# Loading both attention limits in one transfer, hoisting the first scores and two masks above the branch, and building each mask in three dependent steps

### What is the reference?

```python
# attention; n_sink = 4 and window = 128 are int64 scalars read at run time
scores = scale * np.matmul(q, k.transpose(0, 1, 3, 2))
is_sink = pos[None, :] < int(n_sink)
rel = pos[:, None] - pos[None, :]
keep = is_sink | ((rel >= 0) & (rel < int(window)))
scores = np.where(keep, scores, -1000000000.0)
...  # softmax over the keys
attn = np.matmul(a, v)
# experts; modality_id is int64, one per token
logits = x @ w_gate + modality_bias[modality_id]
e_idx = np.argmax(logits, axis=1)
...
out[mask] = gate_w[mask, None] * (np.maximum(x[mask] @ w1[e], 0.0) @ w2[e])
# maxout
h = np.maximum(np.maximum(x @ w1, x @ w2), x @ w3)
return h @ w_out
```

### What was edited?

- The host lays the two limits behind each other in one array, and one transfer brings them to all 128 partitions, in place of two.
- The host lays the modality numbers out as partitions by tiles, so that each partition is filled from one stretch of memory in place of 24 pieces of 8 bytes.
- TensorE does the scores of units 0 and 1 ahead of its wait for `near`.
- VectorE does the two causal steps of all three masks before it waits for the limits. The remaining five steps of a mask become three, two of them fused (`scalar_tensor_tensor`).
- VectorE builds masks 0 and 1 and masks units 0 and 1 before it loads `near` and branches; mask 2 stays in the branch.
- The wide branch of TensorE waits for the four masked scores.

```diff
--- before.py
+++ after.py
@@ -16,7 +16,7 @@
 SK = 8
 
 
-def build_program(nc, q_t, k_t, v_p, v_s, dims, n_sink, window, modality_id, w_gate, modality_bias, w1, w2,
+def build_program(nc, q_t, k_t, v_p, v_s, limits_in, mod_t, dims, w_gate, modality_bias, w1, w2,
                   m_w1, m_w2, m_w3, m_wout, out):
     B, H, S, D = dims
     E, DM, F = w1.shape
@@ -567,11 +567,11 @@
                 pe.matmul(bank[5][:, COUNTS:COUNTS + E], ones[:, :], seen[:, QT, :], start=True, stop=True).then_inc(ranks_ready, 1)
 
             pe.wait_ge(ident_made, 1)
+            scores(0)
+            scores(1)
             pe.wait_ge(near_ready, 1)
             near = pe.value_load(near_i[0:1, 0:1], min_val=0, max_val=1)
             with pe.If(near > 0):
-                scores(0)
-                scores(1)
                 turn_probs(0)
                 scores(2)
                 pe.wait_ge(gate_w_loaded, 32)
@@ -623,6 +623,7 @@
                           start=True, stop=True).then_inc(rows_ready, 1)
 
             with pe.If(near < 1):
+                pe.wait_ge(masked_ready, 4)
                 pe.wait_ge(gate_w_loaded, 32)
                 pe.wait_ge(consts_made, 1)
                 for b in range(B):
@@ -826,9 +827,8 @@
                 act.activation(tmp_b[:, :, :], tmp_a[:, :, :], ACT.Exp).then_inc(exped, 1)
 
 
-            for n, limit in enumerate((n_sink, window)):
-                act.dma_start(limits_i[:, 2 * n:2 * n + 2], limit.bitcast(I32).rearrange("(o m) -> o m", o=1)
-                               .broadcast_to([P, 2])).then_inc(limits_loaded, 16)
+            act.dma_start(limits_i[:, :], limits_in.bitcast(I32).rearrange("(o m) -> o m", o=1)
+                           .broadcast_to([P, 4])).then_inc(limits_loaded, 16)
 
             act.wait_ge(ident_made, 1)
             act.activation(row_sum[:, 2, 0:1], ident[:, 0:1], ACT.Exp)
@@ -839,8 +839,7 @@
                               w_gate.rearrange("(a b d) e -> b d a e", b=2, d=D)[hd, :, :, :]).then_inc(gate_w_loaded, 16)
             act.dma_start(bias_in[:, :, :], modality_bias.rearrange("(o m) e -> o m e", o=1)
                            .broadcast_to([P, 2, E])).then_inc(consts_loaded, 16)
-            act.dma_start(mod_i[:, :, :], modality_id.bitcast(I32).rearrange("(t p w) -> p t w", p=P, w=2)
-                           ).then_inc(consts_loaded, 16)
+            act.dma_start(mod_i[:, :, :].rearrange("p t w -> p (t w)"), mod_t.bitcast(I32)).then_inc(consts_loaded, 16)
             act.wait_ge(near_ready, 1)
             near = act.value_load(near_i[0:1, 0:1], min_val=0, max_val=1)
             with act.If(near > 0):
@@ -1041,31 +1040,16 @@
 
             dve.sem_inc(rows_kept, 1)
             dve.sem_inc(y_kept, 1)
-            dve.wait_ge(limits_loaded, 32)
-            step(dve.tensor_copy(limits[:, :], limits_i[:, :]))
-
-            words = limits[:, :].rearrange("p (n w) -> p n w", w=2)
-            step(dve.tensor_scalar(bounds[:, :], words[:, :, 0], 0.0, 2.0 ** 32, ALU.is_lt, ALU.mult))
-            step(dve.tensor_scalar(bounds_hi[:, :], words[:, :, 1], 2.0 ** 32, None, ALU.mult))
-            step(dve.tensor_tensor(bounds[:, :], bounds[:, :], words[:, :, 0], ALU.add))
-            step(dve.tensor_tensor(bounds[:, :], bounds[:, :], bounds_hi[:, :], ALU.add))
-
-            step(dve.tensor_scalar(fits[:, 0:1], bounds[:, 0:1], float(SK), None, ALU.is_le))
-            step(dve.tensor_scalar(fits[:, 1:2], bounds[:, 1:2], float(P + 1), None, ALU.is_le))
-            step(dve.tensor_scalar(fits[:, 2:3], bounds[:, 1:2], 1.0, None, ALU.is_ge))
-            step(dve.tensor_reduce(fits[:, 0:1], fits[:, :], AX.X, ALU.min))
-            dve.tensor_copy(near_i[:, :], fits[:, 0:1]).then_inc(near_ready, 1)
-
-            def make_mask(t):
+            def causal(t):
                 n = win_of(t)
                 dve.wait_ge(windows_made, t + 1)
                 step(dve.tensor_scalar(rel[:, t, 0:n], key_at[:, t, 0:n], -1.0, query_at[:, t:t + 1], ALU.mult, ALU.add))
                 step(dve.tensor_scalar(kept[:, t, 0:n], rel[:, t, 0:n], 0.0, None, ALU.is_ge))
 
-                step(dve.tensor_scalar(rel[:, t, 0:n], rel[:, t, 0:n], bounds[:, 1:2], None, ALU.is_lt))
-                step(dve.tensor_tensor(kept[:, t, 0:n], kept[:, t, 0:n], rel[:, t, 0:n], ALU.mult))
-                step(dve.tensor_scalar(rel[:, t, 0:n], key_at[:, t, 0:n], bounds[:, 0:1], None, ALU.is_lt))
-                step(dve.tensor_tensor(kept[:, t, 0:n], kept[:, t, 0:n], rel[:, t, 0:n], ALU.max))
+            def make_mask(t):
+                n = win_of(t)
+                step(dve.scalar_tensor_tensor(kept[:, t, 0:n], rel[:, t, 0:n], bounds[:, 1:2], kept[:, t, 0:n], ALU.is_lt, ALU.mult))
+                step(dve.scalar_tensor_tensor(kept[:, t, 0:n], key_at[:, t, 0:n], bounds[:, 0:1], kept[:, t, 0:n], ALU.is_lt, ALU.max))
                 step(dve.tensor_scalar(masks[:, t, 0:n], kept[:, t, 0:n], -NEG, NEG, ALU.mult, ALU.add))
 
             def mask(n):
@@ -1221,13 +1205,32 @@
                                            bias_in[:, m, None, :].broadcast_to([P, NT, E]), ALU.mult))
                 step(dve.tensor_tensor(bias[:, :, :], bias[:, :, :], bias1[:, :, :], ALU.add))
 
+            for t in range(3):
+                causal(t)
+            dve.wait_ge(limits_loaded, 16)
+            step(dve.tensor_copy(limits[:, :], limits_i[:, :]))
+
+            words = limits[:, :].rearrange("p (n w) -> p n w", w=2)
+            step(dve.tensor_scalar(bounds[:, :], words[:, :, 0], 0.0, 2.0 ** 32, ALU.is_lt, ALU.mult))
+            step(dve.tensor_scalar(bounds_hi[:, :], words[:, :, 1], 2.0 ** 32, None, ALU.mult))
+            step(dve.tensor_tensor(bounds[:, :], bounds[:, :], words[:, :, 0], ALU.add))
+            step(dve.tensor_tensor(bounds[:, :], bounds[:, :], bounds_hi[:, :], ALU.add))
+
+            step(dve.tensor_scalar(fits[:, 0:1], bounds[:, 0:1], float(SK), None, ALU.is_le))
+            step(dve.tensor_scalar(fits[:, 1:2], bounds[:, 1:2], float(P + 1), None, ALU.is_le))
+            step(dve.tensor_scalar(fits[:, 2:3], bounds[:, 1:2], 1.0, None, ALU.is_ge))
+            step(dve.tensor_reduce(fits[:, 0:1], fits[:, :], AX.X, ALU.min))
+            dve.tensor_copy(near_i[:, :], fits[:, 0:1]).then_inc(near_ready, 1)
+
+            for n in range(2):
+                make_mask(n)
+                mask(n)
             dve.wait_ge(near_ready, 1)
             near = dve.value_load(near_i[0:1, 0:1], min_val=0, max_val=1)
             at_branch = done[0]
             with dve.If(near > 0):
-                for n in range(3):
-                    make_mask(n)
-                    mask(n)
+                make_mask(2)
+                mask(2)
                 for n in range(NUNITS):
                     b, c = divmod(n, UPB)
                     if b >= 2 and c == 0:
@@ -1534,7 +1537,7 @@
             group(G - 1, 1, G // 2 - 1, last=True)
 
 
-_INS = ["n_sink", "window", "moe_modality_id", "moe_w_gate", "moe_modality_bias", "moe_w1", "moe_w2",
+_INS = ["moe_w_gate", "moe_modality_bias", "moe_w1", "moe_w2",
         "moe2_w1", "moe2_w2", "moe2_w3", "moe2_w_out"]
 
 
@@ -1583,7 +1586,9 @@
     nc = bacc.Bacc("TRN2", target_bir_lowering=False, num_devices=1)
     arrays, args = {}, []
     q, k, v = (head_pairs(inputs[name]) for name in ("q", "k", "v"))
-    laid = [("q_t", across(q)), ("k_t", with_sinks(across(k))), ("v_p", keys_down(v)), ("v_s", sink_rows(v))]
+    laid = [("q_t", across(q)), ("k_t", with_sinks(across(k))), ("v_p", keys_down(v)), ("v_s", sink_rows(v)),
+            ("limits", np.concatenate([np.ravel(inputs["n_sink"]), np.ravel(inputs["window"])])),
+            ("mod_t", np.ravel(inputs["moe_modality_id"]).reshape(-1, P).T)]
     for name, a in laid + [(name, inputs[name]) for name in _INS]:
         a = np.atleast_1d(np.ascontiguousarray(a))
         arrays[f"in_{name}"] = a
@@ -1591,6 +1596,6 @@
     b, hh, s, d = inputs["q"].shape
     shape = (b * s, hh * d)
     out = nc.dram_tensor("out", shape, F32, kind="ExternalOutput").ap()
-    build_program(nc, *args[:4], (b, hh, s, d), *args[4:], out)
+    build_program(nc, *args[:6], (b, hh, s, d), *args[6:], out)
     r = run_bass_kernel_spmd(nc, [arrays], core_ids=[0])
     return r.results[0]["out"]
```

### Where does the old version spend its time?

How to read it: one execution, slowest core, us unless ns; L and a number is a source line. 1 busy time by engine, 2 the same in 40 slices (tenths; PEclk the granted TensorE clock), 3 DMA queues, 4 the chain that set the end, 5 groups by cost and what they waited for, 6 DMA issues and landing times.

```text
span 1009.7 us, 15521 instructions
## 1 busy us (share of the span) xinstructions
PE 953.8 (94%) x5140; PEld 752.7 (75%) x5140; DVE 404.0 (40%) x1308; ACT 312.7 (31%) x759; POOL 95.4 (9%) x175
## 2 busy tenths in 40 slices
PE   3999999998899999799999839999999999999998
PEld 2777677664478888688888638888888888888887
DVE  5678686875532222532222464312313123123120
ACT  2676767663411111411111333111211211112111
POOL 2112212041200000000000040010100100000000
PEclk9999999998899999899999979999999999999999
DMA  4345655370461111341111031020100200100001
GB/s 102 125 156 182 205 184 196 95 274 12 171 218 42 42 42 48 108 125 42 48 46 42 21 104 42 1 84 1 52 32 0 73 10 0 42 1 11 32 1 42
DMA packets 35955, 76.99 MB, mean 76 GB/s; under 512 B 7488, under 2 KB 9536, under 8 KB 35904
## 3 DMA queue, kind: packets, MB, share of 16 engines
q1 hardware_dynamic: 22016, 49.55, 14.3%
q0 software_dynamic: 6080, 19.93, 6.6%
q10 hardware_dynamic: 7808, 6.87, 2.1%
HBM read 52.74 MB, written 23.59 MB: 76 GB/s over the span
## 4 chain that ended last, share of the span: by engine, by line
PE 69%; DVE 1%; DMA 1%; ACT 1%; issue 0%; POOL 0%; DVEq 0%; ACTq 0%; POOLq 0%
PE bank L651 22%; PE bank L653 22%; PE bank L652 21%; PE bank L678 2%; PE bank L755 1%; PE bank L646 1%; DVE w_lo L1379 0%; POOL yr L487 0%; ACT w_hi L930 0%; DMA yr<-y_sorted,pos_out 0%; DMA y_sorted<-y 0%; DVEq L1397 0%; DVE xT_lo L1401 0%; DVE yT_lo L1497 0%; DVE y L1419 0%
## 5 line engine op out<-in xcount | busy, mean ns | idle before, releaser
L653 PE MATMUL bank<-yT_hi,m_lo 128*128 128x512 f32 x432 | 168.1, 389 | 0.0
L813 ACT ACTIVATE probs<-masked,row_min 128x264 f32<-128x264 f32 (+1 forms) x192 | 93.4, 487 | 80.8 <-DVE row_min L1076 80.1
L651 PE MATMUL bank<-yT_hi,m_hi_b 128*128 128x512 f32 x288 | 112.0, 389 | 0.0
L652 PE MATMUL bank<-yT_lo,m_hi_b 128*128 128x512 f32 x288 | 112.0, 389 | 0.0
L1518 DVE TENSOR_TENSOR b_sb<-bank,a_sb 128x512 f32<-128x512 f32 x36 | 24.9, 692 | 187.9 <-PE bank L653 187.9
L653 PEld LDWEIGHTS bank<-yT_hi,m_lo 128*128 128x128 f32 x432 | 81.1, 188 | 16.8
L1000 ACT ACTIVATE gT_hi<-g_sb 128x512 fp32r<-128x512 f32 x36 | 22.8, 632 | 200.1 <-DVE g_sb L1521 200.1
L651 PE MATMUL bank<-w_hi,xT_hi 128*128 128x512 f32 x192 | 77.3, 403 | 6.2 <-DVE w_lo L1379 5.0
L1076 DVE CUSTOM_DVE_ANT_0 masked<-bank,masks 128x264 f32<-128x264 f32 (+1 forms) x192 | 70.5, 405 | 27.9 <-PE bank L509 26.8
L651 PE MATMUL bank<-w_hi,hT_hi 128*128 128x512 f32 x192 | 76.7, 400 | 5.1 <-DVE w_lo L1379 5.1
L509 PE MATMUL bank<-kT,qT 64*128 64x264 f32 (+2 forms) x384 | 67.2, 429 | 12.6 <-issue 11.3
(11 more groups left out here) (209 smaller groups left out, 1590.0 us busy)
## 6 DMA issues: line engine op xcount, KB each, us to landing
w_sb<-in_moe_w SPq DMA_DIRECT2D x6, 2048.0 KB, 10.5
xr<-x_sorted POOLq DMA_DIRECT2D x28, 256.0 KB, 3.0
y_sorted<-y ACTq DMA_DIRECT2D x26, 256.0 KB, 2.0
kT<-in_k_t SPq DMA_DIRECT2D x16, 400.0 KB, 4.4
qT<-in_q_t SPq DMA_DIRECT2D x16, 384.0 KB, 3.3
v_in<-in_v_p SPq DMA_DIRECT2D x16, 384.0 KB, 3.0
out<-o_sb SPq DMA_DIRECT2D x24, 256.0 KB, 2.0
m_sb<-in_moe_w SPq DMA_DIRECT2D x6, 768.0 KB
```

The costliest lines, as they stand in the source:

```text
L651: pe.matmul(psum, a_hi, b_hi, start=first, stop=False)
L652: pe.matmul(psum, a_hi, b_lo, start=False, stop=False)
L653: return pe.matmul(psum, a_lo, b_hi, start=False, stop=last)
L813: last = act.activation(probs[n % 2][:, hd, 0:win_of(t)], masked[n % 2][:, hd, 0:win_of(t)], ACT.Exp, bias=row_min[:, n % 2, hd:hd + 1], s ...
```

### How long did it take before?

| | before |
|---|---|
| time, median of 3 runs | 1013.65 us (1011.21 to 1016.32) |
| the profiled execution's own time | 1011.33 us |
| its span | 1009.7 us |
| PE (TensorE matmul) busy | 953.8 us (94%) |
| DVE (VectorE) busy | 404.0 us (40%) |
| ACT (ScalarE) busy | 312.7 us (31%) |
| POOL (GpSimd) busy | 95.4 us (9%) |
| mean granted TensorE clock | 0.983 of full |

### What was expected?

The first 21 us were taken as a latency chain, with TensorE full from about 61 us. Savings of 2.1, 1.0 and 2.8 us sum to 5.9, cut to 5.4: 1013.65 to 1008.3, with tenths 1008.6 us; range 1004.5 to 1012.5.

### What happened to the run time?

The edit saved 0.86% of the run time.

| | before | after |
|---|---|---|
| time, median of 4 runs | 1013.89 us (1011.21 to 1016.32) | 1005.75 us (1004.24 to 1007.08) |
| the profiled execution's own time | 1011.33 us | 1004.64 us |
| its span | 1009.7 us | 1003.0 us |
| PE / DVE / ACT busy | 953.8 / 404.0 / 312.7 us | 951.9 / 402.1 / 313.0 us |
| mean granted TensorE clock | 0.983 | 0.983 |

The ratio is 0.9914 with a 95% interval of [0.9895, 0.9933]: faster by 0.9%. The medians lie 8.1 us apart and the two profiled spans 6.7 us.

The account below looks back on a forecast made before the run.

Parts of the forecast that it names:

- the two nearly even chances: Whole kernel: faster by over 0.5% was given 0.47, within 0.5% 0.48, as earlier runs spread over 5 us.
- The limits land earlier: Start, VectorE's wait for the second limits transfer: a single transfer is there at about 6.0 us, 2.1 us gone.
- The branch leaves the path of the first two masks: Start, VectorE idle 1.03 us at the branch before the first mask: off the path for masks 0 and 1, 1.0 us gone.
- Eight mask steps leave the path: Start, VectorE's fourteen mask steps at about 0.35 us each: six remain after the limits, eight go, 2.8 us gone.
- Early scores are hidden: Start, TensorE's first scores: they wait for keys only and are hidden; no time was put on them.
- The gate weights hold the sum back to 5.4 us: Turning of unit 1: it stands behind gate weights landing at about 13.1 us, so 5.9 us is cut to 5.4 us.
- The three terms: Start chain: limits 2.1 us, branch 1.0 us and mask steps 2.8 us, summed to 5.9 us.
- Early TensorE work runs slower per matmul ... may eat some tenths: Start, TensorE: early matmuls slower than later ones may eat some tenths, moving the forecast from 1008.3 to 1008.6 us.
- The modality layout is worth nothing: Start, modality transfer: thousands of small packets are removed but nobody waits for them, 0 us.
- A gain at the start is carried to the end: After the start: TensorE is full from about 61 us, so an earlier start should carry through; called less well determined.
- The way to the slower side, a lower clock in the expert stage: Expert stage: TensorE's clock granted less than the mean 0.983, a loss of 1% there and elsewhere, 1019 us; slower 0.05.

### Why was the prediction right, and by more than it said?

The kernel went from 1013.89 to 1005.75 us (ratio 0.9914, interval [0.9895, 0.9933]); 1008.6 us had been predicted, with a range from 1004.5 to 1012.5. The main cause of the gain is that VectorE gives out the first masked scores earlier: TensorE turns the probabilities of unit 1 at 13.19 in place of 18.54 us, which is worth 5.35 us. Behind it another 2.44 us came in the profiled execution: 1.59 us since TensorE's quick rate came earlier, and 0.85 us that go with a shorter third mask. The first part had been predicted, the second hadn't, and 1005.75 us lies near the lower bound. Of the two nearly even chances, faster by over 0.5% (0.47) and within 0.5% (0.48), the first came, and it needed that second part or luck: 5.35 us alone are 0.53%, and some of it was lost on the way.

**The limits land earlier: right, slightly less than said.** 2.1 us were predicted and 1.85 us came (VectorE starts on them at 6.38 in place of 8.23 us). With the two transfers put back into the changed kernel, the start went back to 8.06 us, the turning of unit 1 to 14.75 us and the time to 1007.98 us (ratio 0.9937 [0.992, 0.9954], which overlaps the 0.9914 [0.9895, 0.9933] of the changed kernel).

**The branch leaves the path of the first two masks: right.** 1.0 us was predicted. The first step that needs the limits begins at 8.33 in place of 11.17 us, 2.84 us earlier, of which the limits are 1.85 us: 0.99 us. It was read from the timeline; no run put the branch back alone.

**Eight mask steps leave the path: right, 2.5 in place of 2.8 us.** From the first mask step to the turning of unit 1 it is 4.86 us (8.33 to 13.19) in place of 7.37 us (11.17 to 18.54). A fused step on 128x256 takes 0.48 us, where a plain one took 0.35 to 0.43 us. With the old masks put back behind the branch, and all else as changed, the turning came at 16.62 us and most of the gain was gone: 1010.63 us, ratio 0.9987 [0.9967, 1.0007].

**Early scores are hidden: right.** They start at 7.87 us, once the keys are there, and end ahead of the first masking at 9.35 us. With useless matmuls ahead of them they started 1.67 us later, at 9.54 us; VectorE then waited 0.87 us for them, and the turning of unit 1 came 0.83 us later, at 14.02 us. So scores that start as late as that hold the masks up. TensorE could load `near` only from 8.4 us on (8.26 + 0.15), so behind the branch they would start later than 8.4 us; how much that costs wasn't run.

**The gate weights hold the sum back to 5.4 us: the number was right, the reason wrong.** The three terms were summed to 5.9 us, and then cut because the gate weights were reckoned to land at about 13.1 us. They are issued from 4.79 us and landed after 6.8 us in place of 8.3 us, the later one at about 12.3 us, ahead of the exponent of unit 1 (13.04 us), which is what TensorE started behind. (The later one is issued at 5.54 us and lands after 6.7 to 6.9 us. By the prediction's own rows it starts at about 5.2 us and lands after 8.3 us, which gives 13.5 and not 13.1 us.) The three terms as measured are 1.85 + 0.99 + 2.51 = 5.35 us. Two errors cancelled: terms 0.55 us too large, and a limit that didn't bind.

**"Early TensorE work runs slower per matmul ... may eat some tenths": this is the step that failed.** It had been seen that the early matmuls are slow, but the rate was put in as a loss of 0.3 us, as if the moment at which the slowness ends moved along with the start. It moved further, and the term was a gain. In the kernel before, TensorE worked in pieces between waits for the masks, and four score matmuls still took 1.25 us at 22.99 us; in the changed kernel it works nearly without a gap from 13.19 us on, and four of the same shape take 0.72 us at 17.06 us. Between the turning of unit 1 and the end of unit 2 that gave 2.44 us more. The parts: with only TensorE's gaps filled by useless matmuls, the kernel before needs 7.78 in place of 10.30 us for this stretch (the slow rate cost it 2.52 us), and got faster as a whole, 1010.54 us, ratio 0.9967 [0.9954, 0.998]. With TensorE kept busy ahead of its first scores, the changed kernel needs 6.93 in place of 7.86 us (it still pays 0.93 us). So 2.52 - 0.93 = 1.59 us come from the rate, and 7.78 - 6.93 = 0.85 us from what differs otherwise. That goes with the third mask: it took 1.15 us less (1.63 in place of 2.78 us between the maskings of units 1 and 2), TensorE waits for the exponent behind it in both of these runs, and with the old masks put back the stretch was 10.48 us, no shorter than before. A run with the third mask alone changed wasn't made.

The 1.59 us are those of one execution, and partly luck. Two kernels whose TensorE had the same work and the same short waits needed 8.61 us (the old modality layout) and 9.44 us (the limits in two transfers) for the stretch, in place of 7.86 us; against 6.93 us the rate cost them 1.68 and 2.51 us, and the last is as much as the 2.52 us of the kernel before. That the changed kernel always becomes quick sooner isn't shown.

That the slow rate is TensorE's clock shows in one trace, the kernel before with a burst of useless matmuls up to 13 us. Its granted clock, the number ahead of the last two in a window's row, is 1.00 at first, the level of 2.4 GHz, and then 0.50, the level of 1.2 GHz. It fell between 19.5 and 20.0 us, after TensorE had waited 2.65 us (16.2 to 18.85 us) and worked again, and rose between 26.5 and 27.0 us, while TensorE was busy:

```profile
20.00:26.00 6.00, 4.64 (x24) 2.70 (x23) 3.53 (x19) 3.54 (x12) 0.40 (x1) 0.50 0.00 1
```

At 0.50 the four score matmuls took 1.25 us (at 23.30) and the four turnings 1.12 us, at 1.00 they took 0.72 and 0.63 us. The slow matmuls at the start have these same slow durations, but there the granted clock reads 1.00, as in this window of the kernel before,

```profile
22.00:26.00 4.00, 4.00 (x20) 2.66 (x21) 1.59 (x9) 2.64 (x9) 0.50 (x2) 1.00 0.00 0
```

and 1.00 in a window of the changed kernel in which they are quick, 25 matmuls in 3 us against 20 in 4 us:

```profile
17.00:20.00 3.00, 3.00 (x25) 2.01 (x24) 1.57 (x8) 1.95 (x8) 0.49 (x2) 1.00 0.01 3
```

So the first rise isn't in the record, a later fall and rise are, and at the start the durations decide. The Trainium skill, "TensorE: Matmul & The Clock Gate", section "What's actually happening", says that the throttled state (1.2 GHz) is the default, that activity releases it (2.4 GHz), and that the moment at which it does varies between runs. The traces agree in the kind: the same two sets of durations, and a moment that lay ahead of 17.06 us in the changed kernel and behind 18.25 us in the one with the old modality layout. The section "Seeing it yourself" of the same page warns that the clock events of the trace are not reliable on this chip; the 1.00 beside slow matmuls is such a case.

**The modality layout is worth nothing: right.** With the old layout put back alone the kernel took 1006.20 us, ratio 0.9917 [0.9901, 0.9934]. Its own transfer lands after 6.8 us with the old and 5.9 us with the new layout. The Trainium skill, "DMA: Bandwidth & Descriptors", section "Why small descriptors are slow (HBM only)", says that each packet costs a fixed extra; the landing times agree, but what the numbers are used for comes at 25.6 us, long after they are there at 12.8 us (6.9 us issue, 5.9 us to landing).

**A gain at the start is carried to the end: right, with 1.1 us lost on the way.** The shift was -7.79 us at the end of unit 2, -7.68 at unit 58, -6.85 at unit 59 and -7.00 at the last. The first long piece of the chain behind attention starts 6.70 us earlier, and from it to the last piece the two executions took 722.33 and 722.31 us. What TensorE waited for at unit 59 of the changed kernel isn't known. It didn't come back with the old modality layout, with the two limits transfers, or with the burst of useless matmuls ahead of the first scores, where the shift stayed within 0.1 us over that unit; so it doesn't belong to the change as such.

**The way to the slower side, a lower clock in the expert stage, didn't come.** The mean granted clock is 0.983 in both. But the later stages do vary: with the old modality layout attention ended 7.24 us earlier than before and the last chain piece began at 1002.11 us, only 4.2 us earlier than before (1006.33 us). The time goes with the mean granted clock: 32 further executions of the kernel before took 1008.67 to 1009.74 us at 0.988, 1010.71 to 1014.43 us at 0.983, and 1013.52 us or more below. At 0.983 nine of them took 1012.66 us in the mean and three of the changed kernel 1006.20 us, 6.5 us less. So 6.5 to 7 us is what the change gives by the traces and by this comparison; that it gives the 8.1 us between the medians isn't shown.

### What carries over to other kernels?

At a start made of short steps, count two things: how much earlier each engine gets its work, and whether the work then comes without gaps, since TensorE's matmuls here took 1.7 times as long at the start (1.25 against 0.72 us) and in one trace fell back to that behind a wait of 2.65 us. In the kernel before, a burst of useless matmuls ahead of the gaps gave nothing (ratio 0.9995), while filling the gaps themselves gave 0.3% (0.9967). In the two kernels whose extra matmuls left waits of 0.5 to 1.3 us they stayed quick. Put a range on what the quick rate gives, and not one number: it was 0.0 to 1.6 us here. Move steps that don't need run-time values ahead of the wait for them, and what both sides of a branch can bear ahead of the branch.

### What did the runs show of the hardware that was not expected?

- The moment at which TensorE's matmuls became quick moved with the same work ahead of it: the turning of unit 1 began at 13.19 us in the changed kernel and at 13.21 us with the old modality layout, and the scores behind it took 0.72 us at 17.06 us in the one and 1.25 us at 17.07 us in the other. The end of unit 2 moved by 0.77 us with it.
- The clock was also lost within the waits of a start. With the early burst in the kernel before, the matmuls were quick at 15.47 and 18.85 us; then, behind a wait of 2.65 us, the granted clock fell from 1.00 to 0.50 between 19.5 and 20.0 us and stayed there until 26.5 us.
- The granted clock read 1.00 in the slow window (22 to 26 us of the kernel before) and in the quick one (17 to 20 us of the changed kernel): the slow rate ahead of the first rise isn't recorded as a low clock, in any of the eight traces.
- Two limits in two transfers were there later than both in one: VectorE began on them at 7.97 to 8.23 us in the four traces with two and at 5.90 to 6.38 us in the four with one, although both are issued within 0.9 us.
